# Splitting the second dense matrix into high and low parts, with the low parts made by GpSimd

### What does this kernel compute?

```python
def reference(r, k, v, w, a, b, moe_w_in, moe_w_out, moe2_w_gate, moe2_w1, moe2_w2):
    # 4 batches, 8 heads, 768 steps, head size 40: a recurrence over time
    for t in range(S):
        y[:, :, t] = einsum('bhd,bhde->bhe', r[t], state)
        Sa = einsum('bhde,bhe->bhd', state, a[t])
        state = state * w[t] - outer(Sa, b[t]) + outer(v[t], k[t])
    x = y as 3072 rows of 320
    h = x @ w_in                       # 320 x 2048, "up"
    x2 = maximum(0.01 * h, h) @ w_out  # 2048 x 320, "down": the second dense matrix
    # then a mixture of 8 experts, one for each row, chosen by argmax of x2 @ w_gate
    out = gate * (maximum(x2 @ w1[e], 0) @ w2[e])
```

### What was edited?

`w_out` is loaded in pieces with `w_in`, through two stages (`hraw`, and `uT` which the first chunk does not need yet). ScalarE writes each piece's high part and GpSimd its low part. The slice of hidden values is kept raw in `hraw`; VectorE applies the slope there, ScalarE copies the high part, GpSimd subtracts for the low part, and `down` makes three fp32r products. The low parts stand between GpSimd's loads, `down` comes one slice later on TensorE, and some tiles share space. Further, the scan of VectorE goes in four pieces, the inverse is divided 5, 6, 4 around the output step, and the stores of the solved triangles are exchanged.

```diff
-        wout = fb("wout", [P, NF, DM])
+        wout = [fb("wout_high", [P, NF, DM], F32R), fb("wout_low", [P, NF, DM], F32R)]
-        hT = fb("hT", [P, 2, 2, 2 * P])
+        hraw = fb("hraw", [P, 2, 2, 2 * P])
+        hT = [fb("hT_high", [P, 2, 2, 2 * P], F32R), fb("hT_low", [P, 2, 2, 2 * P], F32R)]
...
+        parts = [("in", j, 1024 * h) for j in range(2) for h in range(2)] + [("rest", 0, 0)]
+        parts += [("out", f, min(FO, NF - f)) for f in range(0, NF, FO)]
...
         def down(pe, m, i):
             pe.wait_ge(hT_out, NS * m + i + 1)
...
-                    mm = nc.tensor.matmul(ps[:, OO + s, 0:DM], hT[:, i % 2, h, s * P:s * P + P],
-                                          wout[:, 2 * i + h, :], start=(i == 0 and h == 0),
-                                          stop=(i == NS - 1 and h == 1))
+                    for x, y in PASSES:
+                        mm = nc.tensor.matmul(ps[:, OO + s, 0:DM], hT[y][:, i % 2, h, s * P:s * P + P],
+                                              wout[x][:, 2 * i + h, :], start=(i == 0 and h == 0 and (x, y) == PASSES[0]),
+                                              stop=(i == NS - 1 and h == 1 and (x, y) == PASSES[-1]))
...
         def raw(act, m, i):
...
+                act.wait_ge(hT_out, NS * m + i - 1)
+            nc.scalar.copy(hraw[:, i % 2], ps[:, HH:HH + 2, 0:2 * P]).then_inc(h_raw, 1)
+
+        def high(act, m, i):
+            act.wait_ge(h_leaky, NS * m + i + 1)
...
+            nc.scalar.copy(hT[0][:, i % 2], hraw[:, i % 2]).then_inc(h_high, 1)
...
+        def low(pool, m, i):
+            pool.wait_ge(h_high, NS * m + i + 1)
...
+            nc.gpsimd.tensor_tensor(hT[1][:, i % 2], hraw[:, i % 2], hT[0][:, i % 2].bitcast(F32),
+                                    ALU.subtract).then_inc(hT_out, 1)
...
+            for n in range(NCH):
+                p, m = n + 1, n - 1
+                if n:
+                    low(pool, m, 4)
+                    low(pool, m, 5)
+                if p < NCH:
+                    pool.wait_ge(d_made, n + 1)
+                    pool.wait_ge(l_stored, 128 * p + 128)
+                    load_r(p)
+                if n:
+                    low(pool, m, 6)
+                    low(pool, m, 7)
                 if n + 2 < NCH:
                     pool.wait_ge(y_made, n + 1)
                     nc.gpsimd.memset(bk[:, :, D:HP], 0.0).then_inc(padded, 1)
+                if n + 3 < NCH:
+                    pool.wait_ge(t1_made, 2 * n + 6)
+                    load_w(n + 3)
+                if p < NCH:
+                    low(pool, n, 0)
+                    low(pool, n, 1)
+                if n + 2 < NCH:
                     pool.wait_ge(w_loaded, NLOAD * 16 * (p + 1))
                     pool.wait_ge(ti_loaded, NTURNED * 16 * (p + 1))
                     load_b(n + 2)
...
+                if p < NCH:
+                    low(pool, n, 2)
+                    low(pool, n, 3)
...
                 scores(n, 0)
                 if dense:
-                    down(pe, m, 6)
+                    down(pe, m, 5)
                 scores(n, 1)
                 if dense:
+                    down(pe, m, 6)
+                outputs(n)
+                if dense:
                     down(pe, m, 7)
-                outputs(n)
...
                     up(pe, n, 1)
-                    down(pe, n, 0)
                     up(pe, n, 2)
                     join_y1(p)
-                    down(pe, n, 1)
+                    down(pe, n, 0)
                     join_t32(p)
...
                     raw(act, n, 0)
                     r_in(p)
                     raw(act, n, 1)
+                    high(act, n, 0)
+                    raw(act, n, 2)
                     from_blocks(p)
-                    raw(act, n, 2)
+                    high(act, n, 1)
                     raw(act, n, 3)
+                    high(act, n, 2)
                     join_y2(p)
                     raw(act, n, 4)
+                    high(act, n, 3)
...
+                if more:
+                    invert(p, range(0, 5))
                 y_in(n)
                 if more:
-                    invert(p, range(0, 8))
+                    invert(p, range(5, 11))
                 x_low(n)
                 if more:
-                    invert(p, range(8, SUB - 1))
+                    invert(p, range(11, SUB - 1))
```

More of the change, by code:

```diff
@@ L76, in fused @@
         glast = sb("glast", [P, 2, PR])
-        reset = sb("reset", [P, PR, C + 1])
-        gn = sb("gn", [P, 2, 8, D])
+        reset = sb("reset", [P, 4, C + 1])
         lt = sb("lt", [P, 2, 2, 8, C])
@@ L81, in fused @@
         xf = sb("xf", [P, PR, C])
-        ti = sb("ti", [P, PR, C])
+        ti = sb("ti", [P, PR, 2 * SUB])
         t32 = sb("t32", [P, PR, 2 * SUB])
         y1 = sb("y1", [P, PR, C])
-        y2 = sb("y2", [P, PR, 2 * SUB])
         u0 = sb("u0", [P, PR, D])
@@ L95, in fused @@
         sign = sb("csign", [P, 2])
+        y2 = uT[:, :, 0:2 * SUB]
+        gn = yn[:].rearrange("p (q o) e -> p o q e", o=2)
         pm = bk[:].rearrange("p (y o q) t -> p y o q t", y=2, o=2)
@@ L100, in fused, with staged @@
         wrest = [fb("wrest_high", [P, F1 // 2], F32R), fb("wrest_low", [P, F1 // 2], F32R)]
-        wout = fb("wout", [P, NF, DM])
+        wout = [fb("wout_high", [P, NF, DM], F32R), fb("wout_low", [P, NF, DM], F32R)]
         wgate = fb("wgate", [P, 3, E])
-        raw_win = wout[:].rearrange("p f n -> p (f n)")[:, 0:2 * F1].rearrange("p (j f) -> p j f", j=2)
-        raw_rest = wout[:].rearrange("p f n -> p (f n)")[:, 2 * F1:2 * F1 + F1 // 2]
         xT = [fb("xT_high", [P, 3, 2 * P], F32R), fb("xT_low", [P, 3, 2 * P], F32R)]
-        hT = fb("hT", [P, 2, 2, 2 * P])
+        hraw = fb("hraw", [P, 2, 2, 2 * P])
+        hT = [fb("hT_high", [P, 2, 2, 2 * P], F32R), fb("hT_low", [P, 2, 2, 2 * P], F32R)]
         x2 = fb("x2", [P, 2, DM])
-        x2T = fb("x2T", [P, 3, 2 * P])
+        x2T = {m: uT[:].rearrange("p i t -> p (i t)")[:, 0:6 * P].rearrange("p (j t) -> p j t", j=3) for m in range(NCH - 1)}
+        FO = 3
+        parts = [("in", j, 1024 * h) for j in range(2) for h in range(2)] + [("rest", 0, 0)]
+        parts += [("out", f, min(FO, NF - f)) for f in range(0, NF, FO)]
+        stages = (hraw[:].rearrange("p k h t -> p (k h t)"), uT[:].rearrange("p i t -> p (i t)"))
+        landed = [sum(32 if kind == "rest" else 16 for kind, _, _ in parts[c % 2:c + 1:2]) for c in range(len(parts))]
+        def staged(c):
+            kind, i, n = parts[c]
+            stage = stages[c % 2]
+            if kind == "in":
+                return stage, lambda x: win[x][:, i, n:n + 1024]
+            if kind == "rest":
+                return stage, lambda x: wrest[x][:]
+            return (stage[:, 0:n * DM].rearrange("p (f n) -> p f n", n=DM), lambda x: wout[x][:, i:i + n, :])
         most = fb("most", [P, 1])
@@ L137, in fused @@
         init, zeroed, padded = sem("init"), sem("zeroed"), sem("padded")
[L138 to L141, removed]
+        pads, ti_loaded, t_stored = sem("pads"), sem("ti_loaded"), sem("t_stored")
+        w_part = [sem("w_part_even"), sem("w_part_odd")]
+        gate_in, w_high, w_low = sem("gate_in"), sem("w_high"), sem("w_low")
+        h_raw, h_leaky, h_high = sem("h_raw"), sem("h_leaky"), sem("h_high")
         x_made, x_high, x_ready = sem("x_made"), sem("x_high"), sem("x_ready")
@@ L189, in up @@
             if m == 0 and i == 0:
-                pe.wait_ge(w_split, 3)
+                pe.wait_ge(w_low, 5)
             if i == 0:
@@ L209, in down @@
             if i == 0:
-                pe.wait_ge(wout_in, 16)
+                pe.wait_ge(w_low, len(parts))
                 if m:
@@ L240, in raw @@
             if NS * m + i >= 2:
+                act.wait_ge(hT_out, NS * m + i - 1)
+            nc.scalar.copy(hraw[:, i % 2], ps[:, HH:HH + 2, 0:2 * P]).then_inc(h_raw, 1)
+        def high(act, m, i):
+            act.wait_ge(h_leaky, NS * m + i + 1)
+            if NS * m + i >= 2:
                 act.wait_ge(h_used, NS * m + i - 1)
-            nc.scalar.copy(hT[:, i % 2], ps[:, HH:HH + 2, 0:2 * P]).then_inc(h_raw, 1)
+            nc.scalar.copy(hT[0][:, i % 2], hraw[:, i % 2]).then_inc(h_high, 1)
         def x2_in(act, m):
@@ L254, in x2T_in @@
                 act.wait_ge(lg_made, m)
-            nc.scalar.copy(x2T[:, 0:2, :].rearrange("p j t -> p (j t)"), ps[:, OO, :])
-            nc.scalar.copy(x2T[0:K3, 2, :], ps[0:K3, OO + 1, 0:2 * P]).then_inc(x2T_out, 1)
+            if m < NCH - 1:
+                act.wait_ge(p_made, 2 * m + 4)
+            nc.scalar.copy(x2T[m][:, 0:2, :].rearrange("p j t -> p (j t)"), ps[:, OO, :])
+            nc.scalar.copy(x2T[m][0:K3, 2, :], ps[0:K3, OO + 1, 0:2 * P]).then_inc(x2T_out, 1)
         def gate_in_(act, m):
@@ L264, in leaky @@
             dve.wait_ge(h_raw, NS * m + i + 1)
-            h = hT[:, i % 2]
-            nc.vector.scalar_tensor_tensor(out=hT[:, i % 2], in0=h, scalar=SLOPE, in1=h, op0=ALU.mult,
```

(149 more changed lines are left out.)

7 lines of the change are left out of this document (1 added, 6 removed).

### What does the profiler show before the change?

The page is one execution under the profiler, slowest core; times in us unless marked ns, Lnnn a source line. Parts: engine busy times, 40 slices in busy tenths (PEclk is TensorE's granted clock), DMA queues, the critical chain, the costliest instruction groups (busy, mean ns, idle before and its releaser), DMA issues. The chain is left out here.

```text
span 1255.5 us, 42659 instructions
## 1 busy us (share of the span) xinstructions
PE 1156.2 (92%) x19313; PEld 857.2 (68%) x19313; DVE 631.6 (50%) x995; ACT 324.5 (26%) x492; POOL 200.1 (16%) x224
## 2 busy tenths in 40 slices
PE   3489999999999999999999999999946999999996
PEld 2477887878888888888887888887732444444443
DVE  5576564654647565655555564522153444444441
ACT  1223131312213131312212131211102333333331
POOL 6111020111111020111111010100001222222221
PEclk8669999999999999999998999998957999999998
DMA  8416022232324032232423031203772101001100
GB/s 162 73 34 142 8 59 39 51 52 43 60 36 66 7 70 29 54 48 43 60 43 59 6 59 20 52 10 125 232 264 93 33 29 34 32 32 34 36 25 5
DMA packets 107097, 74.12 MB, mean 59 GB/s; under 512 B 76446, under 2 KB 96929, under 8 KB 106658
## 3 DMA queue, kind: packets, MB, share of 16 engines
q0 software_dynamic: 11136, 32.13, 13.8%
q1 hardware_dynamic: 72418, 32.79, 10.1%
q10 hardware_dynamic: 23360, 6.44, 2.5%
HBM read 58.73 MB, written 13.24 MB: 57 GB/s over the span
## 5 line engine op out<-in xcount | busy, mean ns | idle before, releaser
L215 PE MATMUL cps<-wout,hT 128*128 128x320 f32 x768 | 235.8, 451 | 0.0
L215 PEld LDWEIGHTS cps<-wout,hT 128*128 128x128 f32 x768 | 140.0, 192 | 54.4 <-issue 2.2
L266 DVE SCALAR_TENSOR_TENSOR hT<-hT 128x512 f32<-128x512 f32 x96 | 66.4, 692 | 165.1 <-ACT hT L242 164.8
L242 ACT COPY hT<-cps 128x512 f32<-128x512 f32 x96 | 56.3, 586 | 332.1 <-PE cps L203 332.1
L1674 PE MATMUL ey_ps<-w,ehT 128*64 x448 | 126.9, 437 | 2.1 <-DVE ew2b L1759 2.1
L1676 PE MATMUL ey_ps<-ew2b,ehT 128*64 128x320 f32 x448 | 126.9, 437 | 0.0
L199 PE MATMUL cps<-xT_high,win_high 128*128 128x256 f32 x384 | 120.7, 314 | 1.2 <-ACT hT L242 0.7
L199 PE MATMUL cps<-xT_high,win_low 128*128 128x256 f32 x384 | 108.6, 283 | 0.0
L199 PE MATMUL cps<-xT_low,win_high 128*128 128x256 f32 x384 | 108.5, 283 | 0.0
L1674 PEld LDWEIGHTS ey_ps<-w,ehT 128*64 128x64 f32 x448 | 61.9, 138 | 67.9 <-issue 19.6
L1651 PE MATMUL eh_ps<-w,exT 128*64 x224 | 102.9, 602 | 0.0
(11 more groups left out here) (215 smaller groups left out, 2076.6 us busy)
## 6 DMA issues: line engine op xcount, KB each, us to landing
w<-in_moe_w SPq DMA_DIRECT2D x8, 1280.0 KB, 14.6
w<-in_moe_w SPq DMA_DIRECT2D x8, 1024.0 KB, 12.1
wa<-in_w POOLq DMA_DIRECT2D x12, 320.0 KB, 7.5
wa<-in_a POOLq DMA_DIRECT2D x12, 320.0 KB, 8.0
bk<-in_b POOLq DMA_DIRECT2D x24, 160.0 KB, 4.6
bk<-in_k POOLq DMA_DIRECT2D x24, 160.0 KB, 5.0
rv<-in_r POOLq DMA_DIRECT2D x24, 160.0 KB, 4.5
rv<-in_v POOLq DMA_DIRECT2D x24, 160.0 KB, 4.8
```

What stands on the lines that cost most here:

```text
L215: mm = nc.tensor.matmul(ps[:, OO + s, 0:DM], hT[:, i % 2, h, s * P:s * P + P], wout[:, 2 * i + h, :], start=(i == 0 and h == 0), stop=(i = ...
L242: nc.scalar.copy(hT[:, i % 2], ps[:, HH:HH + 2, 0:2 * P]).then_inc(h_raw, 1)
L266: nc.vector.scalar_tensor_tensor(out=hT[:, i % 2], in0=h, scalar=SLOPE, in1=h, op0=ALU.mult, op1=ALU.max).then_inc(hT_out, 1)
```

### What were the times without the change?

| what | before |
| --- | --- |
| median of three runs | 1251.97 us (1250.92 to 1252.32) |
| profiled execution, its own time | 1257.22 us |
| its span in the profile | 1255.5 us |
| TensorE matmul busy (PE) | 1156.2 us, 92% |
| TensorE weight load busy (PEld) | 857.2 us, 68% |
| VectorE busy (DVE) | 631.6 us, 50% |
| ScalarE busy (ACT) | 324.5 us, 26% |
| GpSimd busy (POOL) | 200.1 us, 16% |
| mean granted TensorE clock | 0.943 of full speed |

### What happened to the run time?

The edit cost 11.3% of the run time.

The kernel became slower. Its median is 1393.15 us (1390.52 to 1400.25, four runs), against 1252.14 us in the runs of the kernel before beside it: a ratio of 1.113, with a 95% interval of 1.107 to 1.118. The prediction was 1363 us, between 1295 and 1415.

What follows compares the result with a forecast made beforehand. The prediction took TensorE to set the pace in the chunk loop, with other engines' order taking back more than the split saves: 1252 - 58 + 67 + 47 + 8 + 5 + 42 = 1363 us, between 1295 and 1415.

Steps and rivals of the forecast that it cites:

- The twelve fp32r matmuls of a slice save 58 us: Second product on TensorE: a slice falls from 2.42 to 1.8 us, 0.6 us less in 96 slices, 58 us saved.
- GpSimd subtracts slice 6 only behind the loads of r and v: 67 us: Chunk loop: TensorE idles some 6.7 us for GpSimd's late subtract in ten chunks, 67 us lost.
- The loads of ti are issued behind a copy that ends just before TensorE needs them: 47 us: Chunk loop: ScalarE issues them after copying up-slice 2, so TensorE waits 4.3 us more, eleven times, 47 us lost.
- Up-slice 2 directly behind up-slice 1 waits for ScalarE's copy: 8 us: Chunk loop on TensorE: the wait for the copy is 0.7 us, 8 us lost in all.
- The start: about 5 us: Before the first join finishes, eleven weight pieces must be split through two stages, about 5 us lost.
- The half clock after each pause: 42 us: TensorE's granted clock falls to 0.50 around pauses; 21 pauses at about 2 us each cost 42 us.
- The strongest way to the other side: Both chunk-loop waits are covered by overlooked work, giving 1252 - 58 + 5 = 1199 us; chance of faster 0.11.

### Why was the prediction right?

The main cause of the measured outcome is that the new work was put into the lists of GpSimd and ScalarE so that TensorE had to stand twice in a chunk, and ran at half clock after each stop. The trace after the change shows TensorE idle for 63.1 us in all before a slice of the second product (a down-slice), waiting for GpSimd's subtract, and for 47.6 us before a chunk's first join, waiting for the loads of `ti` that ScalarE issued late. With both orders put right and everything else kept, the kernel took 1246.8 us instead of 1393.2. With GpSimd's subtracts alone put ahead of its loads it took 1308.0; with ScalarE's loads of `ti` alone issued one copy earlier, and a down-slice put before the join that needs them, 1329.7.

Point by point, in the order of the prediction's sum:

- *The twelve fp32r matmuls of a slice save 58 us.* The mechanism was right and the size was off: 37 us at most. The prediction compared the 2.42 us for which a slice was busy before with twelve spacings of 0.15 us. But a slice costs the time from its start to that of the next work: 2.35 us before (2.02 for the 16 slices that an up-slice follows), 1.96 us after at full clock. The spacing was right (474.24 to 474.39, 0.15 us); the first record takes 0.25 us before the second starts and the last lets the next work in after 0.24 us, and neither was counted.
- *GpSimd subtracts slice 6 only behind the loads of r and v: 67 us.* Right: 6.49 us in one chunk of the trace, 63.1 us in ten. When GpSimd subtracted first, 0.6 us was left. The subtract took 1.28 us where 1.1 was estimated.
- *The loads of ti are issued behind a copy that ends just before TensorE needs them: 47 us.* The mechanism was right: 47.6 us, but against 7.0 us of such waits before, so about 41 us new.
- *Up-slice 2 directly behind up-slice 1 waits for ScalarE's copy: 8 us.* Right: 7.5 us, and this wait stayed in the kernel with both orders put right.
- *The start: about 5 us.* This step failed in size: the first copy that needs all weight pieces came at 83.28 us instead of 64.19, 19 us later. The 5 us had no working behind them. The prediction counted neither the place of the loads of `ti` in ScalarE's list, behind eight of the pieces, nor the length of GpSimd's subtracts of 960 to 1024 columns, 2.2 to 2.4 us each. With the loads moved ahead of the last pair of these pieces, the kernel with both orders put right fell from 1246.8 to 1240.8 us; with zeros filled in for the second matrix's low parts, to 1236.6.
- *The half clock after each pause: 42 us.* The size came out by luck: 2 us for each pause was a guess. After the wait for loads, `join_y1` took 1.93 us instead of 1.14, the down-slice 3.50 instead of 1.96 and the next join 0.86 instead of 0.66, 2.5 us in all, eleven times; after the wait for GpSimd a down-slice took 3.50 us, 1.5 us more, ten times: 43 us. Neither the guess nor this figure takes off what the kernel before lost in the same way: its mean granted clock was 0.98 in its ten chunks.

One thing was not in the sum: 7.2 us of TensorE's waits for VectorE's `bkT`, which comes later because the product ahead of it is slowed beside GpSimd's subtract; with the subtract cut to 16 columns this wait was gone. By rows the sum is -37.4 + 63.1 + 40.6 + 7.5 + 19.1 + 43.2 + 7.2 = +143 us. The medians differ by 141 us, but the two profiled executions, from which the rows come, by 133.3, so the rows hold about 10 us too much. Two things that the kernel before lost are not taken off in them: 5.3 us of other small waits, and its own half clock, about 8 us by this estimate: in the ten chunks TensorE was busy for 693.0 us before and for 654.1 us with both orders put right and the clock at 1.00, and of these 38.8 us the 80 slices explain 31. The two sizes that were wrong in the prediction, some 20 us too much gain and 14 us too small a start, both worked in the same direction and are more than the 30 us by which the forecast was low; the waits, which were 11 us smaller than forecast, took part of it back.

The strongest way to the other side, that both waits are covered by other work, did not come true: in each place TensorE had no other instruction in its list ahead of the wait. The subtract's own length was the rival cause. Cut to 16 columns, 0.22 us, in the order of the change, it left the kernel at 1369.6 us and 53.5 us of the wait; so it is in the main the place in the list that costs, and the length only a smaller part.

The Trainium skill, in "TensorE: Matmul & The Clock Gate", section "HAM oscillation — how this bites in real kernels", describes the same pattern: a wait for data between tiles lets the clock fall, so that each next tile starts cold. The trace agrees: the granted clock was 0.50 from 463.6 to 466 us, after an idle of 4.35 us, and 1.00 from 470 to 505.

### What carries over to other kernels?

When an engine takes on new work, follow its list in order: what matters is which waits stand ahead of that work, and what the consumer has left to do meanwhile. A subtract of 1.28 us cost 6.5 us of idle because it stood behind a wait for another engine's data and four loads, and 0.6 us of this wait was left in the whole run once it was put ahead of them. Put a load's issue behind the last thing that it truly needs, leave work between that and its use, and look for half clock behind each pause of TensorE: in this kernel a pause of 6.5 us cost another 1.5 us of it and one of 4.3 us another 2.5.

### What did the runs show of the hardware?

- **A GpSimd subtract slows a VectorE product that reads both inputs from SBUF.** `aT` (128x1024, both inputs in SBUF) took 1.22 us in the loop of the kernel before and 2.31 us when a subtract began 0.04 us ahead of it; the product after it, which reads one input from PSUM, took 1.21 us as ever. The two lines of VectorE, of the kernel after:

```profile
487.73 2.31 DVE L996 TENSOR_TENSOR aT<-araw,gx 128x1024 f32<-128x1024 f32 x1
489.97 1.21 DVE L1002 TENSOR_TENSOR bkT<-cps,wr 128x1024 f32<-128x1024 f32 x1
```

  With the subtract cut to 16 columns the mean of `aT` was 1.24 us again. The Trainium skill, in "SBUF — State Buffer", section "Who interferes with whom", says that a VectorE instruction with two SBUF inputs contends with a GpSimd instruction that reads SBUF; the trace agrees, with 1.09 us added beside a subtract of 1.28.
- **The subtract has a steady price for each column.** 512 columns took 1.28 us, 1024 took 2.36 and 16 took 0.22: (2.36 - 1.28) / 512 is 2.1 ns a column. The Trainium skill, in "GPSIMD Engine Reference", section "2.1 Instruction dispatch", puts the floor for two inputs at about 2.5 cycles an element; at the 1.2 GHz of its specifications that is an estimate of 2.1 ns, and the trace agrees.
- **The split gives little.** The twelve fp32r records of 320 columns of a slice (three products for each of four) and their transitions took 1.96 us, against 2.35 us in plain fp32. That is a sixth of the slice. With the two long waits gone a chunk was 2.65 us shorter than its 70.6 us, and a part of that is the half clock that the kernel before still had in its chunks.
